# Bank choice of the spatial product, order of one feed-forward step, and order of copies and roundings in an fp32 attention and gMLP kernel

### Which function is being tuned?

```python
# q, k, v: (2, 8, 768, 64); x: (2, 768, 512)
keep = (pos[None, :] < n_sink) | ((rel >= 0) & (rel < window))
a = softmax(where(keep, q @ k.T / 8, -1e9))
x = (a @ v) laid out as (batch, seq, heads * 64)

theta = x @ w_theta
y = w_tok_r @ (x * cos(theta)) + w_tok_i @ (x * sin(theta))
u = x + y
x2 = u + maximum(u @ w_ch, 0)

h = maximum(x2 @ w_in, 0)              # 1024 columns
g, v = h[..., :512], h[..., 512:]
v_n = layer_norm(v)
v_s = w_spatial @ v_n + b_spatial[:, None]
out = (g * v_s) @ w_out
```

### Which lines change?

It has four parts. The spatial product is written to PSUM buffers 2 and 3 where it was written to 0 and 1, and waits for the last copy of v instead of the last copy of the gate; the result goes to buffer 0 instead of 2. In each chunk's v product, the first two row tiles run their first three channel blocks each, and only then their fourth. In the last attention group ScalarE issues the copy of the value product and both copies of the transposed probabilities before the second tile's exponentials, not after. In the second column range of the first pair ScalarE rounds the keys before the queries.

```diff
@@ -485,7 +485,7 @@
                 pool.tensor_tensor(th_lo[:, c, :], th_raw[:, c, :], th_hi[:, c, :].bitcast(F32),
                                    ALU.subtract).then_inc(s_th_w, 1)
 
-            pool.wait_ge(s_first_hi, 4)
+            pool.wait_ge(s_first_hi, 3)
             pool.tensor_tensor(k_lo[0][:, FIRST_K[1]], k_raw[:, FIRST_K[1]], k_hi[0][:, FIRST_K[1]].bitcast(F32),
                                ALU.subtract).then_inc(s_first_k, 1)
             v_steps(0, 0)
@@ -629,8 +629,11 @@
             act.dma_start(lims_i[:, 2:4], window.partition_broadcast(P)).then_inc(s_lims, 16)
             for part, (q_cols, k_cols) in enumerate(zip(FIRST_Q, FIRST_K)):
                 act.wait_ge(s_qk_first[part], 32)
+                if part:
+                    act.activation(k_hi[0][:, k_cols], k_raw[:, k_cols], ACT.Copy).then_inc(s_first_hi, 1)
                 act.activation(q_hi[0][:, q_cols], q_raw[:, q_cols], ACT.Copy, scale=SCALE).then_inc(s_first_hi, 1)
-                act.activation(k_hi[0][:, k_cols], k_raw[:, k_cols], ACT.Copy).then_inc(s_first_hi, 1)
+                if not part:
+                    act.activation(k_hi[0][:, k_cols], k_raw[:, k_cols], ACT.Copy).then_inc(s_first_hi, 1)
             exps(0)
             exps(1)
             copy_pt(0)
@@ -641,8 +644,12 @@
                 group(g)
             act.wait_ge(s_general, 2)
             by_general = act.value_load(general[0:1, 0:1])
-            for g in range(GROUPS - 2, GROUPS):
-                group(g)
+            group(GROUPS - 2)
+            exps(ALL - 2)
+            copy_o(UNITS - 2)
+            copy_pt(ALL - 4)
+            copy_pt(ALL - 3)
+            exps(ALL - 1)
             copy_x(UNITS - 3)
             total(UNITS - 1)
             act.wait_ge(s_split, 5 * (2 * PAIRS - 1))
@@ -838,7 +845,7 @@
             def first_low_q(part):
 
                 cols = FIRST_Q[part]
-                dve.wait_ge(s_first_hi, 2 * part + 1)
+                dve.wait_ge(s_first_hi, 4 if part else 1)
                 dve.scalar_tensor_tensor(q_lo[0][:, cols], q_raw[:, cols], SCALE, q_hi[0][:, cols].bitcast(F32), ALU.mult,
                                          ALU.subtract).then_inc(s_first_lo, 1)
 
@@ -1144,7 +1151,7 @@
             with dve.Fori(0, FC) as n:
                 for b in range(2):
                     dve.wait_ge(s_vs[b], n + 1)
-                    dve.tensor_tensor(mixed[b][:, :, :], banks[b][:, :, 0:HALFSEQ],
+                    dve.tensor_tensor(mixed[b][:, :, :], banks[2 + b][:, :, 0:HALFSEQ],
                                       b_row[:, :].rearrange("p (h t) -> p h t", h=2), ALU.add).then_inc(s_mixed, 1)
                     dve.wait_ge(s_mixed, 2 * n + b + 1)
                     part = (slice(None), bass.ds(n, 1), slice(b * SEQ, (b + 1) * SEQ))
@@ -1155,7 +1162,7 @@
                 for b in range(2):
                     dve.wait_ge(s_o[b], n + 1)
                     wait_later(dve, s_out[b], 16 * n)
-                    dve.tensor_copy(o_sb[b][:, :], banks[2][:, b, :]).then_inc(s_osb[b], 1)
+                    dve.tensor_copy(o_sb[b][:, :], banks[0][:, b, :]).then_inc(s_osb[b], 1)
 
             result(0)
             with dve.Fori(1, GT // 2) as n:
@@ -1377,13 +1384,14 @@
                 pe.wait_ge(s_u, TURNS)
                 wait_later(pe, s_hg_used, FC * n)
                 pe.wait_ge(s_in_lo, KC)
-                for t in range(VT):
-                    for d in range(KC):
-                        pe.wait_ge(s_x2l, KC * n + d + 1)
-                        rows = slice(t * P, (t + 1) * P)
-                        mm = product(banks[2 + t // 2][:, t % 2, :], x2h[:, d, rows], x2l[:, d, rows],
-                                     in_hi[:, d, HALF:DFF], in_lo[:, d, HALF:DFF], d == 0, d == KC - 1)
-                    mm.then_inc(s_hv, 1)
+                early = [(t, d) for t in range(2) for d in range(KC - 1)] + [(t, KC - 1) for t in range(2)]
+                for t, d in early + [(t, d) for t in range(2, VT) for d in range(KC)]:
+                    pe.wait_ge(s_x2l, KC * n + d + 1)
+                    rows = slice(t * P, (t + 1) * P)
+                    mm = product(banks[2 + t // 2][:, t % 2, :], x2h[:, d, rows], x2l[:, d, rows],
+                                 in_hi[:, d, HALF:DFF], in_lo[:, d, HALF:DFF], d == 0, d == KC - 1)
+                    if d == KC - 1:
+                        mm.then_inc(s_hv, 1)
                 for c in range(FC):
                     for d in range(KC):
                         part = slice(c * P, (c + 1) * P)
@@ -1395,7 +1403,7 @@
             with pe.Fori(1, NCHUNK) as n:
                 chunk(n)
 
-            pe.wait_ge(s_hg_used, FC * NCHUNK)
+            pe.wait_ge(s_hv_sb, VT * NCHUNK)
             pe.wait_ge(s_splo, TILES)
 
             def spatial_block(n):
@@ -1405,7 +1413,7 @@
                     for s in range(TILES):
                         for g in range(2):
                             cols = slice(g * HALFSEQ, (g + 1) * HALFSEQ)
-                            mm = product(banks[b][:, g, 0:HALFSEQ], vh[b][:, s, :], vl[b][:, s, :], sp_hi[:, s, cols],
+                            mm = product(banks[2 + b][:, g, 0:HALFSEQ], vh[b][:, s, :], vl[b][:, s, :], sp_hi[:, s, cols],
                                          sp_lo[:, s, cols], s == 0, s == TILES - 1)
                     mm.then_inc(s_vs[b], 1)
 
@@ -1414,13 +1422,14 @@
                 spatial_block(n)
 
 
+            pe.wait_ge(s_hg_used, FC * NCHUNK)
             pe.wait_ge(s_wo_w, 2)
             def result(n):
                 for b in range(2):
                     pe.wait_ge(s_gl[b], n + 1)
                     wait_later(pe, s_osb[b], n)
                     for c in range(FC):
-                        mm = product(banks[2][:, b, :], gh[b][:, c, :], gl[b][:, c, :], wo_hi[:, c, :], wo_lo[:, c, :],
+                        mm = product(banks[0][:, b, :], gh[b][:, c, :], gl[b][:, c, :], wo_hi[:, c, :], wo_lo[:, c, :],
                                      c == 0, c == FC - 1)
                     mm.then_inc(s_o[b], 1)
```

### Where does the old version spend its time?

The page is one execution under the profiler, slowest core; times in us unless marked ns, Lnnn a source line. Parts: engine busy times, 40 slices in busy tenths (PEclk is TensorE's granted clock), DMA queues, the critical chain, the costliest instruction groups (busy, mean ns, idle before and its releaser), DMA issues.

```text
span 418.2 us, 6948 instructions
## 1 busy us (share of the span) xinstructions
PE 404.5 (97%) x2616; PEld 358.8 (86%) x2616; DVE 214.9 (51%) x432; ACT 173.6 (42%) x440; POOL 188.5 (45%) x135
## 2 busy tenths in 40 slices
PE   3999999989999999999999999999999999999996
PEld 2788888878888999999999878878878799999885
DVE  6677778766779964313317473174163023323221
ACT  3777878785685443313310153252232201101220
POOL 3958989994004679677442000000000665333442
PEclk9999999999999999999999999999999999999999
DMA  7667554100001100230000700000020000000222
GB/s 240 229 188 278 193 201 154 45 2 2 6 0 39 64 2 0 79 123 2 0 2 0 264 2 1 2 0 0 0 79 22 2 0 2 0 0 4 97 100 100
DMA packets 9986, 26.35 MB, mean 63 GB/s; under 512 B 1248, under 2 KB 2528, under 8 KB 9952
## 3 DMA queue, kind: packets, MB, share of 16 engines
q1 hardware_dynamic: 8592, 21.71, 15.0%
q0 software_dynamic: 1072, 4.19, 2.9%
q10 hardware_dynamic: 288, 0.00, 0.0%
HBM read 22.76 MB, written 3.15 MB: 62 GB/s over the span
## 4 chain that ended last, share of the span: by engine, by line
PE 89%; POOL 4%; DVE 2%; issue 1%; ACT 1%; DMA 1%; SPq 0%; DVEq 0%; POOLq 0%
PE ps L1169 25%; PE ps L1171 25%; PE ps L1170 24%; PE ps L1224 6%; PE ps L1191 3%; PE ps L1201 3%; POOL v_d L477 1%; PE ps L1239 1%; PE ps L1232 1%; DMA k_raw<-in_k_t 1%; POOL k_lo L462 1%; PE ps L1203 1%; POOL q_lo L464 1%; DVE x2l L1087 1%; DVE x L1084 1%
## 5 line engine op out<-in xcount | busy, mean ns | idle before, releaser
L1169 PE MATMUL ps<-tok_hi,zl 128*128 128x384 f32 x192 | 64.2, 334 | 0.0
L1171 PE MATMUL ps<-tok_hi,zh 128*128 128x384 f32 x192 | 64.1, 334 | 0.0
L1170 PE MATMUL ps<-tok_lo,zh 128*128 128x384 f32 x192 | 64.1, 334 | 0.0
L573 ACT ACTIVATE probs<-ps,neg_max 128x132 f32<-128x132 f32 (+1 forms) x96 | 35.8, 388 | 15.6 <-DVE neg_max L884 14.4
L1061 DVE TENSOR_TENSOR x_t<-ps,x_t 128x768 f32<-128x768 f32 x16 | 15.3, 956 | 49.6 <-PE ps L1171 49.5
L546 POOL DMA_DIRECT2D wo_raw<-in_moe_w_out x1 | 0.8, 791 | 86.0 <-PE ps L1171 86.0
L541 POOL TENSOR_TENSOR vl<-vn_sb,vh 128x768 fp32r<-128x768 f32 x8 | 19.6, 2445 | 37.2 <-ACT vh L763 37.2
L1169 PEld LDWEIGHTS ps<-tok_hi,zl 128*128 128x128 f32 x192 | 36.0, 188 | 0.3 <-issue 0.2
L1170 PEld LDWEIGHTS ps<-tok_lo,zh 128*128 128x128 f32 x192 | 36.0, 188 | 0.0
L1171 PEld LDWEIGHTS ps<-tok_hi,zh 128*128 128x128 f32 x192 | 36.0, 188 | 0.0
L514 POOL TENSOR_TENSOR zl<-cos_sb,zh 128x768 fp32r<-128x768 f32 x8 | 17.8, 2222 | 34.4 <-ACT zh L714 34.4
(11 more groups left out here) (141 smaller groups left out, 1098.0 us busy)
## 6 DMA issues: line engine op xcount, KB each, us to landing
tok_raw<-in_w_tok SPq DMA_DIRECT2D x6, 768.0 KB, 6.9
v_raw<-in_v_p SPq DMA_DIRECT2D x8, 384.0 KB, 2.9
out<-o_sb SPq DMA_DIRECT2D x12, 256.0 KB, 2.0
k_raw<-in_k_t SPq DMA_DIRECT2D x7, 394.0 KB, 4.1
q_raw<-in_q_t SPq DMA_DIRECT2D x7, 384.0 KB, 3.2
sp_raw<-in_w_sp SPq DMA_DIRECT2D x3, 768.0 KB, 6.3
in_raw<-in_moe_w_in POOLq DMA_DIRECT2D x1, 2048.0 KB, 8.3
th_raw<-in_moe_w_theta SPq DMA_DIRECT2D x1, 1024.0 KB, 8.6
```

What stands on the lines that cost most here:

```text
L573: act.activation(probs[m % 4][:, cols, h], s_ps[m % 2][:, h, cols], ACT.Exp, bias=neg_max[:, m % 2, h:h + 1], accum_out=sums[:, m % GT, h: ...
L1169: pe.matmul(dst, w_lo, m_hi, start=first, stop=False)
L1170: pe.matmul(dst, w_hi, m_lo, start=False, stop=False)
L1171: return pe.matmul(dst, w_hi, m_hi, start=False, stop=last)
```

### How long did it take before?

| what | value |
|---|---|
| median of three executions | 420.25 us |
| the profiled execution's own time | 420.01 us |
| span of its profile | 418.2 us |
| TensorE busy | 404.5 us (97%) |
| VectorE, ScalarE, GpSimd busy | 214.9, 173.6, 188.5 us (51%, 42%, 45%) |
| chain that ended last, share of TensorE | 89% |
| granted TensorE clock | 9 of 10 in every slice, mean 1.0 |

### What did the forecast say?

TensorE was taken to bound the kernel, busy 404.5 us of a 418.2 us span. Gains of 0.7 + 0.9 + 0.1 + 0.4 = 2.1 us gave 418.1 us, between 417.3 and 419.0 us.

### Faster or slower?

The kernel now needs 0.7% less time.

The changed kernel takes 417.46 us (median of 6 executions, 416.22 to 418.09) against 420.41 us before (6 executions, 419.51 to 420.87). The ratio is 0.993, with a 95% interval of 0.9912 to 0.9947: it is faster by 2.95 us, with an interval of 2.2 to 3.7 us. The profiled execution took 417.68 us with a span of 415.9 us, 2.3 us under the span of before.

A forecast was written before the change was run, and what follows sets the result against it.

The forecast's parts named there:

- the spatial product no longer waits for the gate copy: Start of the spatial product: TensorE's wait for the last gate copy goes, all of it on the path, 0.7 us.
- each chunk's stop for the fourth block of x2 goes: V product of each chunk: nine more ready matmuls cover the gap, 0.3 us in each of three chunks, 0.9 us.
- copies ahead of exponentials: End of attention: probabilities' copy moves up some 0.5 us, most of the gain is given back, 0.1 us left.
- the product with theta already waits for the rest: End of attention: first product with theta, at 96.03, waits for a rest VectorE makes from 94.79 on.
- GpSimd's rest of the keys starts 0.54 us sooner: First pair: start at 7.18 instead of 7.72, VectorE's rest of queries ends 0.5 us sooner; 0.4 us after losses.
- The forecast's way to the slower side: End of attention: delayed exponentials and x roundings stall TensorE 2 to 3 us, about 421 us; slower by over 0.2%: 0.03.

### Why was the prediction right, and which terms were mis-sized?

The forecast was 418.1 us, a gain of 2.1 us; the kernel took 417.46 us against 420.41 us, a gain of 2.95 us with an interval of 2.2 to 3.7 us. The direction and the mechanisms of three of four parts held. The main cause is that TensorE no longer stops in the feed-forward stage: with the reordered v product alone the kernel took 419.17 us against 420.42 us, and with the spatial product in v's PSUM buffers alone 419.28 us. Inside the traces the first gives 1.31 us and the second 0.93 to 0.94 us, some 2.25 us together, in every kernel that has them.

1. Forecast: the spatial product no longer waits for the gate copy, 0.7 us. The mechanism was right, the size low. The forecast took the 0.7 us from the list of waits. By starts of matmuls the stop was worth more: 1.07 us from the last gate matmul to the first spatial one shrank to 0.23 us, and the next interval from 0.28 to 0.17 us; counted to the last matmul, 0.93 to 0.94 us were won.
2. Forecast: each chunk's stop for the fourth block of x2 goes, 0.3 us each and 0.9 us for three. This is the term furthest off. The nine ready matmuls did cover the stop. But the gap is not all that a stop costs: the intervals were 0.53, 0.33 and 0.24 us where 0.227 us is the pace, and a few more were slightly long. Each chunk gained 0.44 us and the three 1.31 us. The list of the matmuls' waits showed none of it, since the record of the matmul ahead of the gap (0.39 us) covers most of the 0.53 us; the list of the weight loads' waits had all three, 1.7 us together.
3. Forecast: copies ahead of exponentials give 0.1 us net, since ScalarE ends its list later and the product with theta waits for VectorE's rest of x. That most would be given back was right; as far as the times can tell all of it was: with all four parts the kernel took 417.46 us, and with the copies put back in their old place 417.44 us. TensorE's value product did start 0.58 us sooner (4.32 instead of 4.90 us after the transposes near 88 us). Then TensorE waited 0.5 us for VectorE's rest of x. Part of the cause is that the rest starts no sooner but 0.12 to 0.14 us later; the larger part is that it is held up by whatever GpSimd operation runs at that moment, here until 94.94 us where the rest was due at 94.39 us. Such hold-ups came in kernels without the moved copies too. The forecast had also said that the product with theta already waits for the rest in the kernel before; there its first matmul, at 96.03 us, has no listed wait and starts right behind the transposes.
4. Forecast: GpSimd's rest of the keys starts 0.54 us sooner and VectorE's rest of the queries, which ends behind it, comes 0.5 us sooner, 0.4 us net. Right in mechanism: GpSimd's rest starts at 7.05 to 7.22 us with this part and at 7.70 to 7.72 us without, VectorE's rest still ends 0.55 us after it, and the third tile's scores start 0.50 us sooner on average. The size is open: the kernel with this part alone took 419.95 us against 420.42 us, with an interval from nothing to 0.8 us, and 0.06 to 0.52 us of the head start was left near 88 us.
5. The forecast's way to the slower side: the delayed exponentials and roundings stall TensorE by 2 to 3 us. The stall exists, but it took 0.5 us in the changed kernel, which about cancelled the head start of 0.58 us. In one kernel with moved copies and a later start of GpSimd's last tile it took 0.9 us, and the product with theta started 0.55 us later than in the same kernel with the copies put back.

The terms as measured inside the traces are 0.94 + 1.31 + 0.0 + 0.45 (the last between 0.40 us by the distance from the first scores and 0.50 us by the start of the third tile's), or 2.7 us. By whole times the parts taken alone gained 1.14 us (buffers), 1.25 us (v product) and 0.47 us (keys first), 2.86 us together. What is missing up to 2.95 us lies inside the interval of the measurement either way. Two things that no part sets move single executions by as much. TensorE changes its pace from 0.22 to 0.12 us for 260 columns anywhere from 14.6 to 17.4 us: two kernels with the same code up to there reached the transposes near 88 us at 87.99 and 88.75 us. And from these transposes to the feed-forward stage kernels with the same code there took between 154.27 and 154.79 us.

That the time stayed near the forecast is not the work of errors that cancel. The two largest terms were too small by 0.24 and 0.41 us, which is most of what the sum lacks, and the copies' term was too large by 0.1 us.

### What carries over to other kernels?

On an engine that is busy for 97% of the span, look for stops by the distance between starts of neighbouring instructions, or in the list of the weight loads' waits, not in that of the matmuls' alone: a stop of 0.3 us here was not in the latter and cost 0.44 us. Such stops came where an accumulation needs its last operand block just after it was produced; a second accumulation into another free PSUM buffer, run up to its own last block, filled them at no cost seen here. Moving one engine's operation ahead of another pays only if the next consumer is ready too: the value product gained 0.58 us, and the product behind it waited for a rest of x that was not sooner.

### What was not expected of the hardware?

- A stopped stream of matmuls did not come back at its pace, and why isn't shown: after a gap, intervals of 0.33 and 0.24 us precede those of 0.227 us (512 columns), and one of 0.28 us those of 0.17 us (384 columns).
- Two fp32 rests on VectorE, each with two operands in SBUF, took 1.29 us together where a GpSimd operation ran beside them for only 0.08 us, and 2.05 to 3.48 us in the seven other executions. In six of these the second rest ended 0.54 to 0.55 us (one rest) after a GpSimd operation, in the seventh 1.14 us (two rests) after; the rest of the queries in the first pair ended 0.55 us after. GpSimd is held up too: its rounding took 1.28 to 1.29 us where a rest came in between, and 0.81 to 0.84 us otherwise. The Trainium skill's page "SBUF — State Buffer" says in "SBUF: two separate sides" that these two engines share a port pair as an exclusive lock when VectorE has two SBUF inputs and GpSimd reads SBUF. The traces agree: VectorE ends about one operation's length after GpSimd's, not at a shared rate.
- The moment at which TensorE doubles its pace varied from 14.6 to 17.4 us (in two kernels with the same code up to there), while the granted clock read 1.00 throughout. The kernels with the late doubling (16.9 and 17.4 us) were the latest near 88 us (88.69 and 88.75 us), those near 15.3 us and earlier the earliest (87.61 to 87.99 us).
